# Attention steps of TensorE moved from the middle of each run of twelve products to the front of it, beside the first layer of a fused attention and two-layer kernel

## The edit

`first1` gets no hook into the middle of its twelve products any more. The steps of half 0 are issued in front of `first1` of the next tile (for the very first tile they were there already), and the steps of half 1 in front of all twelve products of `second1` instead of between the sixth and the seventh. The same instructions run on every engine; the order on VectorE, ScalarE and GpSimd is untouched.

```diff
-                def first1(blk, i, amid=lambda t: None):
+                def first1(blk, i):
 
                     pe.wait_ge(w_ready, i + 1)
                     pe.wait_ge(h_read, blk * FT + i + CREDIT)
                     if i == 0:
                         pe.wait_ge(tile_ready, QT * (blk + 1))
-                    first(i, blk % 2, h_ps[:, 0:NT], mm1_done, amid)
+                    first(i, blk % 2, h_ps[:, 0:NT], mm1_done)
...
                         if i + 1 < FT:
-                            if blk == 0 and i == 0:
-                                some(0)
-                            first1(blk, i + 1, lambda t: some(0) if t == 2 and (blk or i) else None)
+                            some(0)
+                            first1(blk, i + 1)
                         elif more:
                             first1(blk + 1, 0)
...
-                        second1(blk, i, range(2))
                         some(1)
-                        second1(blk, i, range(2, KC))
+                        second1(blk, i, range(KC))
```

## The program it belongs to

```python
def reference(q, k, v, n_sink, window, ...):      # q, k, v: 2 batches, 8 heads, 768 positions, 64 wide
    scores = q @ k.T / sqrt(64)                   # n_sink = 4, window = 128
    keep = (pos_k < n_sink) | ((0 <= pos_q - pos_k) & (pos_q - pos_k < window))
    a = softmax(where(keep, scores, -1e9))
    x = (a @ v), heads side by side               # 1536 x 512
    h = relu(x @ w_in);  x = (h * h) @ w_out      # first layer, 512 -> 2048 -> 512
    h = x @ w_in2                                 # second layer, the same sizes
    P = a[0] + a[1]*h + a[2]*h^2 + a[3]*h^3
    Q = 1 + |b[0]|*|h| + |b[1]|*h^2
    return (P / (Q + 1e-6)) @ w_out2              # float32, 1536 x 512
```

## The kernel as it stood

| what | before |
|---|---|
| median of 3 runs | 631.85 us (631.56 to 633.77) |
| profiled execution, its own time | 631.54 us |
| span of its trace | 629.7 us |
| TensorE matmuls busy | 622.2 us, 99% |
| TensorE weight loads busy | 585.1 us, 93% |
| VectorE busy | 443.7 us, 70% |
| ScalarE busy | 375.9 us, 60% |
| GpSimd busy | 358.2 us, 57% |
| share of TensorE in the chain that ended last | 96% |
| granted TensorE clock | 9 in each of the 40 slices (90% or more of full speed) |

### Its profile

The page is one execution under the profiler, slowest core; times in us unless marked ns, Lnnn a source line. Parts: engine busy times, 40 slices in busy tenths (PEclk is TensorE's granted clock), DMA queues, the critical chain, the costliest instruction groups (busy, mean ns, idle before and its releaser), DMA issues.

```text
span 629.7 us, 10366 instructions
## 1 busy us (share of the span) xinstructions
PE 622.2 (99%) x3706; PEld 585.1 (93%) x3706; DVE 443.7 (70%) x703; ACT 375.9 (60%) x853; POOL 358.2 (57%) x441
## 2 busy tenths in 40 slices
PE   8999999999999999999999999999999999999997
PEld 6889999999999999999999999998999999999996
DVE  5655656354655656443577789989999799998995
ACT  4755765365544545443222577778877777778884
POOL 6999866022333334330222469887777677767774
PEclk9999999999999999999999999999999999999999
DMA  8785211052021402000343210021001100001001
GB/s 256 241 261 219 109 43 43 1 164 84 1 85 44 142 17 70 18 2 0 134 134 117 87 66 2 0 101 52 1 1 57 58 37 0 1 1 52 1 0 56
DMA packets 28972, 43.36 MB, mean 69 GB/s; under 512 B 4081, under 2 KB 19441, under 8 KB 28401
## 3 DMA queue, kind: packets, MB, share of 16 engines
q1 hardware_dynamic: 28912, 42.61, 20.4%
HBM read 36.31 MB, written 6.29 MB: 68 GB/s over the span
## 4 chain that ended last, share of the span: by engine, by line
PE 96%; ACT 1%; issue 1%; DVE 1%; POOL 0%; DMA 0%; DVEq 0%; ACTq 0%; POOLq 0%; SPq 0%
PE h_ps L1551 27%; PE y_ps L1863 21%; PE y_ps L1563 21%; PE s_ps L1551 11%; PE o_ps L1551 5%; PE o_ps L1681 3%; PE s_ps L1608 2%; PE s_ps L1630 2%; PE s_ps L1604 1%; PE o_ps L1691 1%; PE y_ps L1604 1%; PE y_ps L1651 1%; DMA consts<-in_consts 0%; PE y_ps L1630 0%; PE o_ps L1651 0%
## 5 line engine op out<-in xcount | busy, mean ns | idle before, releaser
L1551 PE MATMUL h_ps<-xT,weights 128*128 128x384 f32 x960 | 190.2, 339 | 0.4 <-DVE sq L1246 0.3
L1551 PEld LDWEIGHTS h_ps<-xT,weights 128*128 128x128 f32 x960 | 167.3, 188 | 3.7 <-issue 2.5
L1563 PE MATMUL y_ps<-hid,weights 128*128 128x384 f32 x768 | 149.7, 338 | 0.0
L1863 PE MATMUL y_ps<-weights,hid 128*128 128x512 f32 x576 | 141.9, 392 | 0.0
L1563 PEld LDWEIGHTS y_ps<-hid,weights 128*128 128x128 f32 x768 | 132.8, 188 | 0.5 <-issue 0.5
L1863 PEld LDWEIGHTS y_ps<-weights,hid 128*128 128x128 f32 x576 | 107.1, 188 | 19.4 <-POOL hid L789 0.3
L880 ACT ACTIVATE sq<-sq 128x384 f32<-128x384 f32 x64 | 33.4, 522 | 105.3 <-DVE sq L1246 105.3
L789 POOL TENSOR_TENSOR hid<-p_buf,hid 128x384 fp32r<-128x384 f32 x63 | 64.2, 1019 | 46.8 <-ACT hid L1109 46.8
L1207 DVE TENSOR_TENSOR hid<-sq,hid 128x384 fp32r<-128x384 f32 x64 | 46.5, 726 | 60.1 <-ACT hid L839 60.1
L1236 DVE RECIPROCAL s_ps<-q_buf 128x384 f32<-128x384 f32 x32 | 81.9, 2561 | 3.3
L780 POOL TENSOR_TENSOR q_buf<-h_abs,q_buf 128x384 f32<-128x384 f32 x64 | 65.5, 1024 | 18.2 <-ACT q_buf L856 15.1
(11 more groups left out here) (148 smaller groups left out, 873.5 us busy)
## 6 DMA issues: line engine op xcount, KB each, us to landing
weights_raw<-in_w_pack SPq DMA_DIRECT2D x32, 512.0 KB, 4.3
bk_raw<-in_k_pack SPq DMA_DIRECT2D x24, 256.0 KB, 3.6
q_pair<-in_q_pack SPq DMA_DIRECT2D x21, 256.0 KB, 3.5
bv<-in_v_pack SPq DMA_DIRECT2D x24, 128.0 KB, 2.6
y_scratch<-xT SPq DMA_DIRECT2D x2, 1536.0 KB, 6.0
xT<-y_scratch SPq DMA_DIRECT2D x2, 1536.0 KB, 6.5
out_y<-out_stage SPq DMA_DIRECT2D x3, 768.0 KB, 3.6
inv_cols<-in_q_pack SPq DMA_DIRECT2D x3, 256.0 KB, 3.4
```

Of the source, the lines that this page charges most:

```text
L1551: ins = nc.tensor.matmul(by_tile(bank), weights[:, i, wp, W_IN, t * P:(t + 1) * P], x_part(parity, xp, t), start=(t == 0 and n == 0), stop ...
L1563: ins = nc.tensor.matmul(y_ps[:, m, 0:NT], weights[:, i, wp, W_OUT, m * P:(m + 1) * P], hid[:, i % 2, gp, :], start=(i == 0 and n == 0), s ...
L1863: ins = nc.tensor.matmul(y_bank(turn, t), hid2[:, i % RING, gp, t * P:(t + 1) * P], weights[:, i, wp, W_OUT, :], start=(i == 0 and n == 0) ...
```

## A guess before measuring

The prediction took TensorE to bound the kernel, its weight loads following almost without a gap. Its terms, 2.6 + 0.7 - 2.2, gave about 1.1 us more: 632.9 us, between 630.4 and 635.6.

## Timing with the edit

Run time went up by 0.53%.

| what | before | after |
|---|---|---|
| median | 632.22 us (6 runs) | 635.35 us (6 runs, 634.96 to 635.72) |
| ratio to before | 1 | 1.0053, 95% interval 1.0043 to 1.0063 |
| span of the trace | 629.7 us | 633.7 us |
| TensorE matmuls busy | 622.2 us | 624.0 us |
| TensorE weight loads busy | 585.1 us | 584.6 us |

A forecast was written before the change was run, and what follows sets the result against it.

The forecast's parts named there:

- only waits can move the time: Whole kernel, TensorE bounding: no instruction is removed or added, attention steps and products only change places.
- the step behind a copy would wait: Blocks 0 to 2, half-1 B before half-0 A: A waits some 0.2 us at 13 pairs, 2.6 us.
- GpSimd's masks would cost 0.7 us more at two places: Twice GpSimd's masking follows ScalarE's copy and the weighing waits for it: an estimated 0.7 us more.
- The two terms of cost: 2.6 us for A steps waiting on ScalarE's copies, plus 0.7 us for weighings waiting on GpSimd's masks.
- the 2.2 us given back: TensorE's waits before products into h_ps (2.5 us, 11 places) and weighing (1.3 us): 2.2 us taken as saved.

## Review

### Why the prediction was right in its mechanism and off in the size of its terms

**The main cause.** The kernel became 3.1 us slower (0.53%) because attention steps of half 0 that follow a B or F of half 1 (transposes of probabilities or of row inverses) were issued about a microsecond (six products) earlier, while ScalarE's copy of those transposes, and GpSimd's masks behind it, still came only after relu, square and high part of the hidden tile, a chain that starts at the end of the twelve products into `h_ps`. With only those 15 steps put back in the middle of their runs, and all others left in front, the kernel took 632.2 us, 1.000 times the time before. With the half-0 steps moved and those of half 1 left in the middle, it took 635.4 us, the whole loss: for the step that waits on a B or F it makes no difference where that B or F stands, as its answer comes at the same moment either way. With the half-1 steps alone moved it took 633.4 us, 1.15 us more than before, by other waits: half 1 then follows half 0 by six products, too few for VectorE's reading of scores, for the row inverses and for the masks (0.38 to 0.74 us at four places). Below, A23 and B22 are the scores (with the weighing, at odd numbers) and the transposes of pairs 23 and 22, and F5 the transposes of the row inverses of tile 5.

**That only waits can move the time: right.** The instructions are the same, TensorE's weight loads were busy 585.1 us before and 584.6 us after, and the stage beside the first layer lost 3.55 us in about nine places.

**That the step behind a copy would wait: right in kind, wrong in size and spread.** The prediction took one such pair, found a slack of 0.84 us for a shift of 1.05 us, and put 0.2 us of wait on each of 13 pairs, 2.6 us in all. The schedule has 12 pairs of a B in half 1 and an A in the next half 0. One of them, B22 and A23, waits 0.77 us longer for its scores; A20 waits 0.35 us where it waited 0.37 us before, and the others 0.13 us or less. In the very pair that the prediction read (transposes of B46, scores of A47) the copy ends now just in time, 272.86 for a start at 272.98, as the timeline after shows:

```profile
270.29 0.40 ACT L928 ACTIVATE bprobs<-bnegs,neg_max 128x144 f32<-128x144 f32 x1
270.55 0.32 PEld L1630 LDWEIGHTS s_ps<-ident,bprobs 128*128 128x128 f32 x2
...
270.92 0.56 DVE L1246 TENSOR_SCALAR sq<-h_ps 128x384 f32<-128x384 f32 x1 [1.08 <-PE h_ps L1551]
271.51 0.53 ACT L880 ACTIVATE sq<-sq 128x384 f32<-128x384 f32 x1 [0.73 <-DVE sq L1246]
...
272.50 0.36 ACT L910 ACTIVATE bprobs<-s_ps 128x256 f32<-128x256 f32 x1
...
272.98 0.19 PEld L1608 LDWEIGHTS s_ps<-bkT,bq_hi 128*128 128x128 f32 x1
```

Before, ScalarE was still in the exponentials of the step ahead when relu ended (267.68), and the square began at 267.92; those exponentials moved ahead with their step, so the square now follows relu at once, and the missing 0.2 us is there. Where ScalarE has more to do, nothing of this helps: in front of A23 a weight conversion (1.04 us, in block 0 alone) and the exponentials hold the square 0.7 us after relu's end, before and after. The copy ended only 0.35 us ahead of A23's scores before, which is less than half the slack of the pair that was read. Steps next to an F were not counted at all and lost more: F3, behind the copy of B16, 0.37 us, and A25, behind the copy of F5, 0.55 us. So scores and transposes lost 1.7 us in three places, where 2.6 us in thirteen were forecast.

**That GpSimd's masks would cost 0.7 us more at two places: too little.** The weighing waits longer for them at four places: 0.52 us at A19 (0.78 for 0.26), 0.29 us at A23 (0.79 for 0.50), 0.53 us at A41 (0.68 for 0.15) and 0.17 us at A37 (0.31 for 0.14), 1.5 us together. The two terms of cost come to 3.2 us for the 3.3 us that were forecast, but the one was too large by 0.9 us and the other too small by 0.8 us, so that their sum fits is luck.

**What was not foreseen.** B39 waits 0.55 us on VectorE's reading of the scores of A39 in half 1 ahead of it, as VectorE puts the relu first and was itself late with the splits of queries and keys into high and low parts. Another 0.28 us, in front of the first products into `y_ps`, comes before any step that the change moved, so it is hardly an effect of it: there the order is the same, and VectorE's low part took 1.16 us beside GpSimd where it took 0.56 us in the trace before. Without it the stage lost 3.3 us, which fits the 3.1 us of the medians.

**The step that failed: the 2.2 us given back.** The prediction counted most of the 3.8 us that weight loads spent with no releaser shown (2.5 us in 11 places ahead of the products into `h_ps`, 1.3 us ahead of the weighing) as waits that the change would close. Only one was: the 0.41 us in front of the tile with A45, where relu had been late, is gone, for the reason given (VectorE's splits began 0.06 us before TensorE turned from the products into `h_ps` to those into `y_ps`, and in the kernel after 0.90 us before it). The total in front of `h_ps` fell from 2.5 to 2.1 us with 10 of the 11 places left. Nine of those are 0.17 us each, directly behind a weighing, and the three places where products into `y_ps` follow a weighing have the same 0.17 us, before and after alike. So they belong to that change of instructions and not to a wait for `h_ps`. The tenth is 0.51 us at the first hidden tile, which the change does not touch. In front of the weighing 0.45 us lies ahead of the moved steps, and the rest comes in pieces of 0.15 to 0.25 us that stay or grow. With 0.4 in place of 2.2 us the predicted sum of 1.1 us would have been 2.9 us, for a measured 3.1 us; that this comes so near rests on the luck in the two terms of cost. So the forecast of "somewhat slower, within the range" (632.9 us, 630.4 to 635.6) held with 0.25 us to spare (635.35), but the likeliest case was put at 1.1 us where 3.1 us was measured. The ratio, 1.0053 with 1.0043 to 1.0063, lies about the border of 0.5%; above it stood a chance of 0.17, which looks too low.

**What stays open.** Whether every one of the small waits closes by taking the copies first on ScalarE could not be separated from GpSimd and VectorE colliding in block 0: that kernel took 633.9 us, with the old waits behind a B or F gone and two new ones of 1.27 and 1.06 us.

### What to carry to other kernels

When steps are moved on the engine that bounds the kernel, ask for each pair of step and follow-up what the answer hangs on. If the other engines give it behind work that is released by something that does not move, a pair that moves as one loses slack all the same, and the pairs with little slack decide, here one with much other work on the answering engine, not one picked as typical. And before a gap is counted as a gain, look whether it recurs with the same length behind the same kind of instruction: then it is likely no wait, and moving steps will not close it.

### What the runs showed of the hardware

ScalarE took its instructions in the order in which they are written. With the copy written behind the square it came 2.63 us after the transposes although its operand had long been there; with the copy written first, the wait of 0.77 us in front of A23's scores was gone. The Trainium skill, "PSUM — Partial Sum Buffer", section "Engine vs sequencer instructions", says that the queues of ScalarE, VectorE and GpSimd are strictly first in, first out; the traces agree with it.

The same VectorE subtraction (64x512, two SBUF inputs) took 0.69 us at the least and at the median and 1.11 us beside GpSimd's weight subtractions in the kernel with the copies first, and the second split (128x512) 0.69 us at the least, 0.80 us at the median and 1.13 us there. The Trainium skill, "SBUF — State Buffer", section "Who interferes with whom", says that a VectorE instruction with two SBUF inputs contends with a GpSimd instruction that reads SBUF. The longer durations agree with it.
